# An attention kernel with two expert stages: the first four tiles are transposed before they are scaled, and the weights are split in half pieces on VectorE

## What was changed

First, tiles 0 to 3 are loaded straight into `rs` and `ks`, transposed as they are, and multiplied by the power table on the way out of PSUM (`scaled_turned`, DVE, 128x512, the table in one direction for r and backwards for k). For this the table `powers` is now built in the transposed layout itself, from `wq`, that ACT's queue loads. `tab_r` and `tab_k` are still made, now both copied out by ACT; the unturned k of these tiles is scaled in place later (`scale_k_late`), for `update` alone. Second, the diagonals of tiles 0, 1, 2 and 4 to 7 go to ACT, that of tile 3 stays on POOL; DVE also takes over `own_weight` of tiles 5, 6, 7. Third, each quarter of the weights is split in two half pieces, one at each block of chunk 0, and all lower halves are on DVE. `update` of tiles 2 and 3 moves behind `h(0)`, loads are reordered, and loads of r and k for tiles 4 to 7 wait for nothing. `w_step` is one multiplication on POOL.

```diff
+        def own_products(eng, it, to):
+            src = (first[it].rs[:, :, 0:D], first[it].ks[:, :, 0:D]) if it < B else (rkv[:, it % B, 0], rkv[:, it % B, 1])
+            raises(eng.tensor_tensor(to[:, :, :], src[0], u_rep[:, :, :], ALU.mult), "ru_done")
+            wait(eng, "ru_done", it)
+            raises(eng.tensor_tensor(to[:, :, :], to[:, :, :], src[1], ALU.mult), "ruk_done")
...
                 def load_rk(it):
                     n, b = it // B, it % B
-                    wait(sp, "scaled", it - B)
-                    wait(sp, "ruk_done", it - B)
+                    if n == 0:
+                        sp.dma_start(first[b].rs[:, :, 0:D], r_v[b, n]).then_inc(first_loaded[b], 16)
+                        sp.dma_start(first[b].ks[:, :, 0:D], k_v[b, n]).then_inc(first_loaded[b], 16)
+                        return
+                    if n > 1:
+                        wait(sp, "scaled", it - 2 * B)
+                        wait(sp, "ruk_done", it - B)
...
                 pool.wait_ge(u_loaded, 16)
+                pool.wait_ge(tabled, 15)
                 own_weight(0, first_ruk[0])
...
                 for it in range(B, NTILE):
-                    own_weight(it, ruk)
+                    if it not in OWN_DVE:
+                        own_weight(it, ruk)
                     rest_of_v(it, vz[:, it % 2])
-                    own_diagonal(it)
-                    if it == B + 2:
-                        wout_low(pool, 2)
-                        win_low(pool, 3)
-                    if it == B + 3:
-                        wout_low(pool, 3)
+                    if it not in DIAG_ACT:
+                        own_diagonal(it)
...
+                        if c == 0 and f % 2 == 0:
+                            split_wout(f // 2)
+                        if c == 0 and f % 2 == 1 and f < NF1 - 3:
+                            split_win(f // 2 + 2)
+                        if c == 0 and f % 4 == 0:
+                            own_diagonal(it, range(H // 2 if f else 0, H))
+                        if c == 0 and f % 4 == 3 and f < NF1 - 1:
+                            own_diagonal(it + 1, range(H // 2))
...
+                def scaled_turned(it):
+                    a = first[it]
+                    for j, (dst, tab) in enumerate(((a.rT, powers[:, :, :]), (a.kT, powers[:, :, ::-1]))):
+                        wait(dve, "tr_done", it, j + 1)
+                        raises(dve.tensor_tensor(dst[:, :].rearrange("p (q t) -> p q t", q=NPAIR),
+                                                 a.banks[j][:, :].rearrange("p (q t) -> p q t", q=NPAIR), tab, ALU.mult), "tr_sb")
...
+                        if c == 0 and f % 2 == 0 and f < NF1 - 2:
+                            win_low(f // 2 + 1)
+                        if c == 0 and f % 2 == 1:
+                            wout_low(f // 2)
...
                         raises(last, "h_done")
+                        if c == 0 and f == 0:
+                            update(2)
+                            update(3)
```

More of the change, by code:

```diff
@@ L220, in stage_ab @@
         win_halved, wout_halved = sem("win_halved"), sem("wout_halved")
+        first_loaded = [sem(f"first_loaded{i}") for i in range(B)]
         rk_loaded = [sem(f"rk_loaded{i}") for i in range(B)]
@@ L287, in load_v @@
                     n, b = it // B, it % B
+                    wait(sp, "u_done", it - B)
                     wait(sp, "y_done", it - B)
@@ L432, in square_x, with own_diagonal @@
                     raises(act.activation(xsq[:, kk], xbuf[:, kk], ACT.Square), "x_sq")
-                def own_diagonal(it):
+                def own_diagonal(it, heads=range(H)):
                     wait(act, "q_ready", it)
[L436 to L441, removed]
+                    if it >= B:
+                        wait(act, "y_done", it - 1)
+                    for h in heads:
+                        last = act.activation(tile_set(it).sc_m[:, h], ident[:, :], ACT.Copy, scale=q[:, it % B, h:h + 1])
+                    if H - 1 in heads:
+                        raises(last, "diag_act")
                 act.wait_ge(filled, 1)
@@ L746, in update @@
                     wait(pe, "masked", it)
+                    if it < B:
+                        wait(pe, "k_scaled", it)
                     for pr in range(NPAIR):
@@ L762, in make_y @@
                     wait(pe, "vz_done", it)
+                    wait(pe, "masked", it)
                     if n:
@@ L811, in turn_logits, with turn_tables, flip_table @@
                     raises(pe.transpose(l_ps[:, P:2 * P], lg_t[:, :], ident[:, :]), "l_done")
-                pe.wait_ge(tabled, 14)
-                for kk in range(KD):
-                    last = pe.transpose(x_ps[0][:, kk * P:(kk + 1) * P], powers_t[:, kk], ident[:, :])
-                last.then_inc(powers_turned, 1)
-                pe.wait_ge(tab_r_done, 1)
-                pe.wait_ge(filled, 2)
-                pe.matmul(x_ps[1][:, 0:HD], flip, flat(tab_r[:, :, :]), start=True, stop=True).then_inc(flipped, 1)
-                pe.wait_ge(tabled, 15)
+                def turn_tables():
+                    pe.wait_ge(tabled, 15)
+                    for pr in range(NPAIR):
+                        last = pe.transpose(x_ps[2][:, pr * P:(pr + 1) * P], powers[:, pr], ident[:, :])
+                    last.then_inc(powers_turned, 1)
+                def flip_table():
+                    pe.wait_ge(tab_r_done, 1)
+                    pe.wait_ge(filled, 10)
+                    pe.matmul(l_ps[:, 0:HD], flip, flat(tab_r[:, :, :]), start=True, stop=True).then_inc(flipped, 1)
+                pe.wait_ge(filled, 9)
                 turn_rk(0)
                 turn_rk(1)
+                turn_tables()
+                turn_rk(2)
                 scores(0)
-                turn_rk(2)
+                flip_table()
                 scores(1)
+                pe.wait_ge(tab_k_done, 1)
                 turn_rk(3)
+                scores(2)
+                make_y(0)
+                scores(3)
+                make_y(1)
                 update(0)
-                make_y(0)
-                scores(2)
+                make_y(2)
                 update(1)
-                make_y(1)
-                scores(3)
-                update(2)
-                make_y(2)
-                update(3)
                 make_y(3)
```

244 lines of the change are left out of this document (121 added, 123 removed).

## What the kernel has to compute

```python
for t in range(S):                                   # stage 1: linear attention with decay w
    cur = einsum('bhd,bhe->bhde', u[None] * kt, vt)
    y[:, :, t] = einsum('bhd,bhde->bhe', rt, state + cur)
    state = w[None, :, :, None] * state + einsum('bhd,bhe->bhde', kt, vt)
h = x @ w_in                                         # stage 2: x is y as (3072, 384), w_in (384, 2048)
g = where(h >= 1, h, where(h <= -1, 0.0, (h + 1)**2 / 4))
x = g @ w_out                                        # w_out (2048, 384)
logits = norm(x) @ norm(expert_emb).T / tau          # stage 3: 8 experts, each token to its best one
out[mask] = gate_w[mask, None] * (maximum(x[mask] @ w1[e], 0) @ w2[e])
```

## Baseline

| | |
|---|---|
| median of 3 runs | 806.8 us (805.24 to 806.94) |
| the profiled execution | 806.01 us, its span 804.3 us |
| mean granted clock of TensorE | 0.971 |
| TensorE busy | 739.9 us (92%) |
| VectorE busy | 425.6 us (53%) |
| ScalarE busy | 304.3 us (38%) |
| GpSimd busy | 149.6 us (19%) |

### Profiler output for the unedited kernel

The page is one execution under the profiler, slowest core; times in us unless marked ns, Lnnn a source line. Parts: engine busy times, 40 slices in busy tenths (PEclk is TensorE's granted clock), DMA queues, the critical chain, the costliest instruction groups (busy, mean ns, idle before and its releaser), DMA issues. The chain is left out here.

```text
span 804.3 us, 12788 instructions
## 1 busy us (share of the span) xinstructions
PE 739.9 (92%) x4978; PEld 619.3 (77%) x4979; DVE 425.6 (53%) x677; ACT 304.3 (38%) x505; POOL 149.6 (19%) x170
## 2 busy tenths in 40 slices
PE   3789898999999999999999999999359999999995
PEld 2668687788877887788878888888249999998985
DVE  6778765575647565475746564544354323223232
ACT  2546443543445343544444443644233212122120
POOL 7433531222222211122222200000060000000000
PEclk9999988999999999999999999999769999999998
DMA  8792110211121111111110000000360202202021
GB/s 150 197 226 48 20 30 11 70 30 21 30 69 31 31 30 22 59 30 31 28 43 1 1 1 30 11 1 1 106 212 1 79 0 79 79 1 78 0 78 39
DMA packets 88316, 40.36 MB, mean 50 GB/s; under 512 B 77112, under 2 KB 84928, under 8 KB 88256
## 3 DMA queue, kind: packets, MB, share of 16 engines
q1 hardware_dynamic: 86800, 34.61, 17.2%
q10 hardware_dynamic: 1456, 4.93, 1.6%
HBM read 30.10 MB, written 9.44 MB: 49 GB/s over the span
## 5 line engine op out<-in xcount | busy, mean ns | idle before, releaser
L856 PE MATMUL x_ps<-g_p,wout_hi 128*128 128x512 f32 x576 | 186.7, 405 | 3.5 <-DVE g_p L672 3.4
L870 PE MATMUL h_ps<-x0T,win_hi 128*128 128x512 f32 x576 | 180.1, 394 | 1.2 <-DVE x0T L601 1.2
L472 ACT ACTIVATE above<-h_ps,minus_one 128x512 f32<-128x512 f32 x96 | 65.9, 687 | 196.4 <-DVE mid L681 196.4
L681 DVE TENSOR_SCALAR mid<-h_ps 128x512 f32<-128x512 f32 x96 | 66.2, 690 | 124.7 <-PE h_ps L870 124.5
L856 PEld LDWEIGHTS x_ps<-g_p,wout_hi 128*128 128x128 f32 x576 | 104.4, 190 | 32.3 <-DVE g_p L672 6.5
L870 PEld LDWEIGHTS h_ps<-x0T,win_hi 128*128 128x128 f32 x576 | 107.5, 189 | 24.4 <-DVE x0T L601 1.5
L1401 PE MATMUL ch_ps<-x_p,w_p 128*128 128x512 f32 x432 | 109.2, 400 | 11.9 <-DVE w_p L1467 11.9
L685 DVE TENSOR_TENSOR mid<-mid,above 128x512 f32<-128x512 f32 x96 | 82.6, 861 | 70.0 <-ACT mid L473 70.0
L856 PE MATMUL x_ps<-g_p,wout_lo 128*128 128x512 f32 x288 | 113.2, 393 | 0.0
L870 PE MATMUL h_ps<-x0T,win_lo 128*128 128x512 f32 x288 | 112.6, 391 | 0.0
L1390 PE MATMUL cy_ps<-w_p,h_p 128*128 128x384 f32 x576 | 107.7, 336 | 0.0
(11 more groups left out here) (208 smaller groups left out, 652.1 us busy)
## 6 DMA issues: line engine op xcount, KB each, us to landing
xr<-xT_scratch SPq DMA_DIRECT2D x8, 768.0 KB, 4.7
rkv<-in_r SPq DMA_DIRECT2D x24, 192.0 KB, 3.0
rkv<-in_k SPq DMA_DIRECT2D x24, 192.0 KB, 3.4
rkv<-in_v SPq DMA_DIRECT2D x24, 192.0 KB, 2.8
xT_scratch<-xbuf ACTq DMA_DIRECT2D x6, 768.0 KB, 3.3
out<-acc SPq DMA_DIRECT2D x12, 384.0 KB, 2.4
win_raw<-in_moe_w_in SPq DMA_DIRECT2D x48, 64.0 KB, 2.7
wout_raw<-in_moe_w_out SPq DMA_DIRECT2D x4, 768.0 KB, 6.3
```

The lines of the kernel that those rows point to most:

```text
L472: raises(act.activation(above[:, f % 2], h_ps[f % 2][:, :], ACT.Relu, bias=minus_one[:, :]), "over")
L681: raises(dve.tensor_scalar(mid[:, f % NM], h_ps[f % 2][:, :], -1.0, 1.0, ALU.max, ALU.min), "clamped")
L856: last = pe.matmul(x_ps[kk][:, :], (wout_hi, wout_lo)[a][:, f, cols], g_p[:, f % NG, b], start=(f == 0 and n == 0), stop=(f == NF1 - 1 and ...
L870: last = pe.matmul(h_ps[f % 2][:, :], (win_hi, win_lo)[a][:, f // QF, kk, cols], x0T[:, c % 2, b, kk], start=(kk == 0 and n == 0), stop=(k ...
```

## Measured

Faster: a run takes 0.83% less time than it did.

The changed kernel took 797.98 us (median of 6 runs, 796.76 to 801.61) beside 805.13 for the kernel before (6 runs on the same chip): a ratio of 0.9917, 95% interval 0.9892 to 0.9942. The profiled execution took 799.54 us.

The account below looks back on a forecast made before the run. TensorE was busy 92% but unevenly; a chain through engines, none full, bounded the opening, and waits with halved clock cost chunk 0. Terms -6.4, +2.9, -6.0, +0.95, +0.4 from 806.8 gave 798.6, stated as 798.0; range 792.5 to 803.5 us.

Parts of the forecast that it names:

- The opening: Stretch up to h(0) of chunk 0: h(0) would start at 32.6 instead of 38.98, -6.4 us.
- The flip: TensorE's flip of the turned table in the opening, forecast at 15.3, behind tile 2's transposes and scores(0).
- The race for the ports: scale_k_late(1) on DVE against POOL's diagonal of tile 3: taken as 0, about +1.9 us if POOL is first.
- First blocks: Chunk 0 from h(0) to down(0): masks of tile 4 late, down(0) at 19.95 instead of 17.05, +2.9 us.
- over 3 us with 0.50 behind: Sign of being right: TensorE waits over 3 us before update(4), granted clock 0.50 behind it.
- Later blocks: Chunk 0 after down(0): -6.0 us at tile 6, +0.95 for masks at tiles 5 and 6, +0.4 at expert rows.
- the next clamp starts at +6.1: DVE in block 4k+3: added work delays the clamp two us, so 0.6 us of waiting at tiles 5 and 6 each.
- The clock did fall at the expert rows: Judges the rival that the clock stays up there: -11 to -13 us, about 794.5; chance 0.17.
- ScalarE did not become the bound of tiles 5 to 7: Judges the rival that ACT bounds chunk 0, masks late: +14.4, together +6 us, 812; chance 0.07.
- POOL takes its port first: One cause (+1.9 us) in the rival that the opening gains only half: 801; chance 0.19.
- The opening's gain was kept in full at `h(0)`: Judges the rival that the opening gains only half, +2 to +4 us on the chain: 801; chance 0.19.
- no change: Rival: waits at tiles 4 to 7 eat the opening's gain, within 0.2% of 806.8 us; chance 0.04.

Follow-up runs that it names:

- e3: The changed kernel with update(2) and update(3) issued ahead of h(0) again; 795.67 us, 0.9889 of before.
- e2: The changed kernel with the diagonal of tile 4 on POOL instead of ACT; 798.62 us, 0.9911 of before.
- e10: The changed kernel with the edits of e1, e2, e3, e8 and e9 together; 788.33 us, 0.9790 of before.
- e12: The changed kernel with the edits of e1, e8 and e9 together; 793.23 us, 0.9851 of before.
- e9: The changed kernel with r*u*k of tiles 5 to 7 back on POOL; 796.93 us, 0.9895 of before.
- e8: The changed kernel with the last lower half of w_out (block 15) before the scaling of tile 8; 798.24 us, 0.9910 of before.
- e1: The changed kernel with w_out's halves in chunk 0 taken on DVE before r*u*k; 799.33 us, 0.9944 of before.
- e5: The changed kernel with the new opening alone, chunk 0 keeping its old division of work; 802.43 us, 0.9983 of before.
- e11: The changed kernel with the edits of e2, e3, e8 and e9, so e10 without e1; 787.98 us, 0.9784 of before.

## Afterwards

### Why the prediction was right, and where it was not

The total was right: 798.0 predicted, 797.98 measured. That the two agree to the last digits is luck: the sum gave 798.6 from a median of before of 806.8 (3 runs), I went down to 798.0 without a reason, and the median of all six runs of before is 805.13. As a difference, -8.15 was forecast and -7.15 measured. The working is better judged on the profiled execution, for which it gave 797.9 and which took 799.5: the terms missed by -0.5, -0.7, +3.2 and -0.4 us.

**The opening: right, -6.89 for -6.4.** TensorE before the table is turned; then the row of DVE where the first `causal` waits for ACT, which I put at 19.4, with DVE's scalings, and POOL beside them:

```profile
10.04 1.11 PE L762 MATMUL a_ps<-ident,rs 128*128 128x128 f32 x4 [1.48 <-DMA ks<-in_k]
...
11.80 1.06 PE L852 MATMUL x_ps<-ident,xbuf 128*128 128x128 f32 x4
```

```profile
19.18 1.33 DVE L607 COPY_PREDICATED sc_m<-mask,h_ps 128x512 f32<-128x512 int32 x2 [3.68 <-ACT sc_m L447]
...
24.66 0.55 DVE L589 TENSOR_TENSOR ks<-ks,tab_k 128x384 f32<-128x384 f32 x1
...
28.54 1.24 DVE L589 TENSOR_TENSOR ks<-ks,tab_k 128x384 f32<-128x384 f32 x1
```

```profile
24.82 2.14 POOL L387 TENSOR_TENSOR sc_m<-ident,q 128x1024 f32<-128x1024 f32 x1 [4.89 <-DVE q L599]
...
28.36 1.00 POOL L260 TENSOR_TENSOR ruk<-ruk,rkv 128x384 f32<-128x384 f32 x1
```

The flip came at 15.32 (15.3 predicted), but by terms that cancel. The table was ready at 9.7, not 10.75. TensorE began to turn it only at 11.80, since the transposes of tile 1, which I had hidden before the table, waited 1.48 us for the transfer of k: a wait for a transfer in the opening, which I had named as a sign of being wrong. From the turned table to the flip it then took 2.5 us instead of 3.4. `causal(0)` started at 19.18 behind ScalarE's diagonal, and the multiplications out of PSUM took 0.69 and 0.68 us although POOL's 1.00 us product started 0.11 us after the first of them (DVE at 9.78, POOL at 9.89). The race for the ports went as taken: DVE's scaling at 24.66 was first and took 0.55, POOL's diagonal began 0.16 later. The scaling of the next tile lost such a race, behind POOL's 28.36, and took 1.24; that I had not counted.

**First blocks: the mechanism right, the term a little large (+2.2 for +2.9).** DVE waits for the update that now stands behind `h(0)`, and ScalarE does the whole diagonal before `above` of the second block:

```profile
36.22 0.56 DVE L573 TENSOR_TENSOR ks<-rkv,tab_k 128x384 f32<-128x384 f32 x1 [3.25 <-PE x_ps L784]
```

```profile
41.35 2.44 ACT L447 ACTIVATE sc_m<-ident,q 128x128 f32<-128x128 f32 x8
43.69 0.67 ACT L484 ACTIVATE above<-h_ps,minus_one 128x512 f32<-128x512 f32 x1
```

e3 shows the first by undoing it, e2 the second, but only in the wait (2.86 to 1.62). The difference of e10 and e12 shows that together they cost 4.9 us, the low clock behind `h(0)` in it. Before `update(4)` I had named over 3 us with 0.50 behind; it was 2.86, with 0.66 over the five microseconds behind.

**Later blocks: the step that failed.** I had -6.0 for tile 6, +0.95 for masks and +0.4 for the expert rows, -4.65 together; measured is -1.43 (89.21 to 87.78). The failed step is "the next clamp starts at +6.1 ... so 0.6 of waiting at tiles 5 and 6". The clamp was late as worked out, but I followed its lateness only to the masks, which waited for nothing in after. The half of `w_out` that I had placed in the same list has a reader of its own, `down` of the same block, and that one comes first. DVE in block 3 of after:

```profile
58.43 0.55 DVE L568 TENSOR_TENSOR rs<-rkv,tab_r 128x384 f32<-128x384 f32 x1
58.90 0.55 DVE L573 TENSOR_TENSOR ks<-rkv,tab_k 128x384 f32<-128x384 f32 x1
59.37 0.55 DVE L258 TENSOR_TENSOR ruk<-rkv,u_rep 128x384 f32<-128x384 f32 x1
59.95 0.56 DVE L260 TENSOR_TENSOR ruk<-ruk,rkv 128x384 f32<-128x384 f32 x1
60.55 0.55 DVE L599 TENSOR_REDUCE q<-ruk 128x8 f32<-128x384 f32 x1
61.02 0.95 DVE L654 TENSOR_TENSOR wout_lo<-wout_raw,wout_hi 128x768 fp32r<-128x768 f32 x1
```

The half ends at 61.97, and `down(2)` starts at 62.11. The same list at block 15 gives the wait before `down(14)`, which I missed altogether, and a second loss behind it (DVE, then POOL):

```profile
132.21 0.95 DVE L654 TENSOR_TENSOR wout_lo<-wout_raw,wout_hi 128x768 fp32r<-128x768 f32 x1
133.07 2.38 DVE L701 TENSOR_TENSOR g_p<-mid,g_p 128x512 fp32r<-128x512 f32 x1
```

```profile
132.37 2.54 POOL L387 TENSOR_TENSOR sc_m<-ident,q 128x1024 f32<-128x1024 f32 x1 [21.69 <-DVE q L599]
```

In the trace's own numbers: tile 6 -6.0, as predicted; the three waits +4.0 (3 x 1.43 - 0.25 of before); the expert rows -3.2 (before 3.16 and 3.0 for the clock, after 1.23 and 4 x 0.43 = 1.7); the end +3.8 (3.16 - 0.76, and 5 x 0.28 = 1.4 for the clock). Sum -1.4. So two misses of +3.1 and +3.8 us (e9 and e8 take back 3.8 and 3.0) stood against an expert-row wait that I had put 3.6 us too high, and the first two cannot be called foreseen. The first and the last of the three hang together. In e1, where `w_out`'s half comes in time, TensorE waits 0.65 and 0.24 at tile 5, 0.67 at tile 6, and 2.17 and 0.95 around the expert rows, near the 0.6, 0.6, 1.35 and 2.2 that I had worked out: in after the wait for the half takes their place and uses up part of them. Chunk 1 started at 139.10, not at about 137.

**The rivals.** The clock did fall at the expert rows, if for a shorter time. ScalarE did not become the bound of tiles 5 to 7. "POOL takes its port first" happened once, for 0.7 us, beside a gain that still held. The opening's gain was kept in full at `h(0)`, but e5 shows that by itself it is nearly "no change": 0.17%.

### What to carry to other kernels

When work is moved to another engine, follow each piece of its new queue to its own first reader; the reader that one watches (here the masks) need not be the first that is late (here `down`, for a weight). Before taking a wait away, look at what TensorE would wait for next: e1 removed three waits of 1.4 us and gained nothing, e9 took load off the engine that fed both waits and gained 3.8 in that stretch. Work that a waiting engine could do for nothing should stay ahead of the wait: two updates of 1.03 us cost 2.6 us of the chunk once they stood behind it (in the profile; the median of e3 alone is not clear of noise).

### What the runs showed of the hardware

- Runs of one kernel differ by several microseconds, and the clock accounts for it only in part. In after, time follows it: three runs at a mean granted clock of 0.979 took 796.76 to 796.79 us, two at 0.975 took 799.18 and 799.54, one at 0.973 took 801.61. That is 5 us between runs of the same program, two thirds of the gain measured. In before, on the chip of e1, it does not: three runs at 0.967 took 803.29 to 805.47, four at 0.971 803.56 to 806.47, one at 0.975 804.74. A single profile is therefore no measure of an edit of 1 to 2 us; e2, e8 and e9 were each misread by one.
- One place of it was found. Seven kernels have a wait of 2.11 to 3.04 us before `h(0)`. In the profiled executions of after and e1 the clock stayed up behind it; in those of e2, e5, e8, e9 and e12 it fell (0.72 and 0.66 in the stretches above; `h(0)`'s first row 1.22 us in four of them, instead of 0.74). In e3, e10 and e11, where the updates fill that wait, it stayed up each time. Why it stayed up in two of the seven is open, but the executions had parted before, where their code is still the same. The first `scores` took 1.16 us in after and in e1, and 1.46 to 1.62 in e2, e8, e9 and e12, whose `h(0)` came at 32.74 to 32.80 instead of 31.86 and 32.09 (after, then e9):

```profile
14.23 1.16 PE L772 MATMUL h_ps<-rT,kT 48*128 48x128 f32 x16
```

```profile
14.42 1.62 PE L772 MATMUL h_ps<-rT,kT 48*128 48x128 f32 x16
```

- The length of a wait did not say whether the clock falls. Behind 1.43 us at 62.11 it was 1.00, behind 1.23 us at 114.86 it was 0.57; behind 1.59 us at 44.01 it was 1.00 in e11, behind 1.58 at the same place 0.62 in e10. The wait before does not settle it either: it was 0.65 us in e11 and 1.24 in e10, but in e2 the clock fell behind 1.62 us although the wait before was 0.48. The Trainium skill ("TensorE: Matmul & The Clock Gate", "What's actually happening") says that the gate follows how busy the array has been. These traces agree in so far as the length of one wait does not settle it, and do not show more. That section says nothing of single gaps, nor that two waits with work between make the clock fall: both were my reading of it in the prediction. It fell in after (0.57 over 116 to 120).
- A DVE operation with both inputs in SBUF that starts behind one of POOL's is held for the whole length of that one: L701 took 2.38 us instead of 0.68 and ended 0.54 after the 2.54 us of POOL's diagonal had. The Trainium skill ("SBUF — State Buffer", "SBUF: two separate sides") has this as an exclusive lock; the trace agrees. The operations with one input in PSUM that ran beside POOL took their usual 0.69 and 0.68.
